# Soft-capped attention and an ELU feed-forward: the second half of q's two parts written by a transfer

## The edit

In the overlapped rounds after the first (heads 13 to 47), ScalarE writes q_his on the lower 64 partitions only, and VectorE q_los on the lower 64 only. Both now lie side by side in one tile, q_pair. After the first tanh and exp of a round ScalarE waits for q_los of the next head and issues one transfer, of both parts, from the lower to the upper 64 partitions (64 rows of 2 x 448 float32, 224 KB). TensorE waits for that transfer ahead of the next head's first scores. Head 12, the first overlapped one, is still written by the engines, and heads 0 to 11 stay as they were.

```diff
-        q_his = [sb(f"q_his{i}", [P, S], F32R) for i in range(2)]
-        q_los = [sb(f"q_los{i}", [P, S], F32R) for i in range(2)]
+        q_pair = [sb(f"q_pair{i}", [P, 2, S], F32R) for i in range(2)]
...
+        q_his = [q_pair[i][:, 0, :] for i in range(2)]
+        q_los = [q_pair[i][:, 1, :] for i in range(2)]
...
+        q_copied = [sem(f"q_copied{i}") for i in range(2)]
...
                     if n < H:
                         pe.wait_ge(q_doubled, n + 1)
+                    elif n == H:
+                        pe.wait_ge(q_hi_ready, n + 1)
                     else:
-                        pe.wait_ge(q_hi_ready, n + 1)
+                        pe.wait_ge(q_copied[i], 16 * ((n - H + 1) // 2))
...
                 last = nc.scalar.copy(q_his[i][0:D, :], turned[0:D, 0:S])
-                if n >= H:
+                if n == H:
                     last = nc.scalar.copy(q_his[i][D:P, :], turned[0:D, 0:S])
                 last.then_inc(q_hi_ready, 1)
+
+            def copy_q(n):
+
+                act.wait_ge(q_lo_ready, n + 1)
+                act.dma_start(q_pair[n % 2][D:P, :, :].bitcast(F32),
+                               q_pair[n % 2][0:D, :, :].bitcast(F32)).then_inc(q_copied[n % 2], 16)
...
                     soft_exp(2 * n)
+                    if n + 1 < TOTAL:
+                        copy_q(n + 1)
                     gap(b, plan[s][0])
...
-                for rows in (slice(0, D), slice(D, P)):
+                for rows in (slice(0, D), slice(D, P)) if n <= H else (slice(0, D),):
                     last = nc.vector.tensor_sub(q_los[i][rows, :], turned[0:D, 0:S],
                                                 q_his[i][0:D, :].bitcast(F32))
                 last.then_inc(q_lo_ready, 1)
```

## What the kernel has to compute

```python
# q, k, v: (4, 12, 448, 64) float32; w_in: (768, 2048); w_out: (2048, 768)
def attn(q, k, v, cap):
    scores = np.matmul(q, k.transpose(0, 1, 3, 2)) / np.sqrt(64)
    scores = cap * np.tanh(scores / cap)
    scores = scores - np.max(scores, axis=-1, keepdims=True)
    attn = np.exp(scores)
    attn = attn / (np.sum(attn, axis=-1, keepdims=True) + 1e-09)
    return np.matmul(attn, v)

x = attn(q, k, v, cap).transpose(0, 2, 1, 3).reshape(4 * 448, 768)
h = x @ w_in
g = np.where(h > 0.0, h, np.exp(np.minimum(h, 0.0)) - 1.0)
out = g @ w_out
```

## Where the time went without the edit

| what | us |
|---|---|
| median of 3 executions | 689.25 |
| the profiled execution's own time | 688.34 |
| its span in the profile | 686.5 |
| TensorE matmul (PE) busy | 667.3 (97%) |
| VectorE (DVE) busy | 545.6 (79%) |
| ScalarE (ACT) busy | 473.7 (69%) |
| GpSimd (POOL) busy | 65.5 (10%) |
| TensorE's granted clock | full speed, in all 40 slices |

### Its profile

One profiled execution on the slowest core, in us unless ns is written; L12 is line 12 of the kernel. 1 busy time (PEld: TensorE's weight loads), 2 busy tenths in 40 slices (PEclk: granted clock), 3 DMA queues, 4 the chain that ended last, 5 costly groups with the idle time before them and its releaser, 6 DMA issues.

```text
span 686.5 us, 9367 instructions
## 1 busy us (share of the span) xinstructions
PE 667.3 (97%) x3223; PEld 588.6 (86%) x3223; DVE 545.6 (79%) x876; ACT 473.7 (69%) x653; POOL 65.5 (10%) x99
## 2 busy tenths in 40 slices
PE   7999899999899999999999999999999999999997
PEld 5665798977889899999889999999999999999996
DVE  4898999999999999989899899999999885443000
ACT  6999699998988558888878657888888532331000
POOL 4423100011011000010111000001111100000000
PEclk9999999999999999999999999999999999999999
DMA  6355377787797759889766558889774527887663
GB/s 152 78 153 156 96 260 260 231 278 251 243 290 252 249 188 246 222 218 298 197 201 220 158 168 228 241 230 264 226 217 166 182 93 234 237 268 249 236 209 61
DMA packets 144575, 144.28 MB, mean 210 GB/s; under 512 B 93560, under 2 KB 118544, under 8 KB 138384
## 3 DMA queue, kind: packets, MB, share of 16 engines
q1 hardware_dynamic: 140368, 140.45, 68.2%
q0 software_dynamic: 2304, 2.89, 1.7%
q10 hardware_dynamic: 1856, 0.34, 0.3%
HBM read 112.90 MB, written 30.76 MB: 209 GB/s over the span
## 4 chain that ended last, share of the span: by engine, by line
PE 59%; issue 23%; DMA 9%; DVE 6%; ACT 2%; POOL 1%; SPq 0%; POOLq 0%; DVEq 0%; ACTq 0%
PE acc_ps L498 14%; PE acc_ps L499 14%; PE acc_ps L500 14%; PE o_ps L452 4%; DMA den_rows<-den_sb 4%; DMA recip_rows<-recip_compact 4%; PE s_ps L437 2%; PE s_ps L431 2%; PE o_ps L473 2%; PE o_ps L477 2%; DMA denom<-recip_rows 1%; POOL denom L1082 1%; DVE prob_lo L814 1%; DVE q_los L787 1%; DMA qk_nat<-in_k 1%
## 5 line engine op out<-in xcount | busy, mean ns | idle before, releaser
L498 PE MATMUL acc_ps<-x_hi,w_pair 128*128 128x448 f32 x379 | 139.4, 368 | 1.8 <-DVE e_sb L919 1.8
L498 PE MATMUL acc_ps<-g_hi,w_pair 128*128 128x448 f32 x384 | 140.7, 366 | 0.0
L499 PE MATMUL acc_ps<-g_lo,w_pair 128*128 128x448 f32 x384 | 140.5, 366 | 0.0
L500 PE MATMUL acc_ps<-g_hi,w_pair 128*128 128x448 f32 x384 | 140.2, 365 | 0.0
L499 PE MATMUL acc_ps<-x_lo,w_pair 128*128 128x448 f32 x379 | 138.7, 366 | 0.0
L500 PE MATMUL acc_ps<-x_hi,w_pair 128*128 128x448 f32 x379 | 138.5, 365 | 0.0
L661 ACT ACTIVATE prob<-s_ps,tanh_scale 112x896 f32<-112x896 f32 x78 | 78.3, 1004 | 22.8 <-PE s_ps L437 22.1
L664 ACT ACTIVATE prob<-prob,cap_sb 112x896 f32<-112x896 f32 x84 | 87.8, 1046 | 2.7
L717 ACT ACTIVATE e_sb<-acc_ps 128x448 f32<-128x448 f32 x64 | 34.6, 540 | 76.1 <-PE acc_ps L500 59.0
L814 DVE TENSOR_TENSOR prob_lo<-prob,prob_hi 112x896 fp32r<-112x896 f32 x72 | 78.0, 1084 | 1.6 <-ACT prob_hi L672 1.6
L498 PEld LDWEIGHTS acc_ps<-x_hi,w_pair 128*128 128x128 f32 x379 | 71.2, 188 | 9.3 <-DVE w_pair L939 2.9
(11 more groups left out here) (90 smaller groups left out, 1001.4 us busy)
## 6 DMA issues: line engine op xcount, KB each, us to landing
w_pair<-w_split SPq DMA_DIRECT2D x48, 768.0 KB, 5.5
w_pair<-w_split SPq DMA_DIRECT2D x36, 1024.0 KB, 5.3
w_split<-w_pair SPq DMA_DIRECT2D x16, 768.0 KB, 5.3
w_split<-w_pair SPq DMA_DIRECT2D x12, 1024.0 KB, 7.4
qk_nat<-in_q SPq DMA_DIRECT2D x72, 112.0 KB, 4.7
qk_nat<-in_k SPq DMA_DIRECT2D x70, 112.0 KB, 4.9
w_raw<-in_moe_w_in SPq DMA_DIRECT2D x16, 384.0 KB, 4.0
w_raw<-in_moe_w_out SPq DMA_DIRECT2D x12, 512.0 KB, 4.8
```

Source lines behind the costliest of these rows:

```text
L498: nc.tensor.matmul(acc[:, 0:S], wh, rows_hi(a), start=first and a == 0, stop=False)
L499: nc.tensor.matmul(acc[:, 0:S], wh, rows_lo(a), start=False, stop=False)
L500: last = nc.tensor.matmul(acc[:, 0:S], wl, rows_hi(a), start=False, stop=final and a == blocks[-1])
```

## Timing with the edit

Run time went up by 0.91%.

The changed kernel is slower: 696.0 us median (693.52 to 698.54) against 688.83 us for the kernel before, measured beside it; the ratio is 1.0091, interval 1.0072 to 1.0109. The forecast was 687.2 us, range 683 to 693.5.

What follows compares the result with a forecast made beforehand. The prediction took TensorE to bound the overlapped rounds almost everywhere. Its terms, -3 us before 190 us, -0.5 after and +1.5 for late copies, summed to -2 us: 687.2 us, range 683 to 693.5.

Steps and rivals of the forecast that it cites:

- TensorE bounds the overlapped rounds, and after 190 us at most 3 us can return: Overlapped rounds: TensorE busy 362.95 of 366 us from 190 to 556 us; 3 us credited before 190 us, 0.5 after.
- ScalarE wins nothing, since the issue costs it about 0.5 us: Overlapped rounds: a wait for q_lo and an issue of about 0.5 us replace ScalarE's 0.525 us copy; no gain.
- Slack of 9 us in a long round, 5 to 7 in short ones; landing near 4.8 us; a charge of 1.5 us: Before the next head's scores: most copies land within the slack; those that don't are charged 1.5 us.
- The strongest way to the other side: Copies take 6 to 8 us, some 20 short rounds wait 0.5 us, near 697 us; over 0.5% slower, chance 0.24.

## Afterwards

### Why the prediction was wrong

**The cause.** The change trades 35 ScalarE copies and 35 VectorE subtractions for 35 transfers of 224 KB on DMA engines that were already busy 70 to 82% of the time from 110 to 556 us. The saved work alone is worth 9.6 us (679.2 us with the upper halves left out, no second write and no transfer). The transfers give back 15.8 us and end the kernel at 696.0. The greater part of that follows the bytes: the same transfers into a spare tile, whose data no engine needs, cost 14.2 us over the kernel without them (695.1 us), and with 4 KB in place of 224 KB only 3 us (682.9 us), which is not clear of noise. With TensorE's wait kept, cutting 224 to 32 KB gives 7.1 us back (688.7 us). What is left of the cost at 32 KB, 8.7 us, goes at least in part with the wait itself, since scores that could start on results of the engines must now wait for a landing: TensorE still waits 6.4 us, and the clock halves at two of its pauses. In the changed kernel's own trace the lost time stands at TensorE's waits for the copy, 12.8 us, and at the half clock behind them, 5.5 us. But they can't be taken for the whole price: with that wait alone removed only 6.0 us came back. Each of these differences is uncertain by about 3 to 4 us.

**TensorE bounds the overlapped rounds, and after 190 us at most 3 us can return.** The terms taken from this reading were too small. The prediction credited 3 us before 190 us, for 11 rounds, and 0.5 us after it; the saved work gave 9.6. Only 9 of the 35 copies are issued before 190 us in the changed kernel. Compared matmul by matmul, the kernel with the upper halves left out is 5.6 us ahead where the kernel before stands at 190 us and 9.5 us ahead at the end, so 3.9 us came after 190 us, a little more than the bound. TensorE's pauses between its first feed-forward product and its last scores fall from 12.1 to 4.7 us when that work goes: most of its idle time was VectorE or ScalarE being late, so the idle time itself was the better estimate than a share of it.

**ScalarE wins nothing, since the issue costs it about 0.5 us.** Wrong. The queue's 0.47 us run beside ScalarE's own work: with the transfers into the spare tile, an issue stands at 489.22 us inside an exponential, and the next cast starts 0.03 us after that exponential ends. Waiting for q_lo cost nothing either (680.2 us with that wait alone, against 679.2 without it).

**Slack of 9 us in a long round, 5 to 7 in short ones; landing near 4.8 us; a charge of 1.5 us.** This term was mis-sized. The landing was read off transfers of half the size, at their median. The copies landed after 5.3 us in the median and 9.6 at most, and it is the tail that counts: five late copies stopped TensorE for 12.8 us, in pauses of up to 4.9 us. From its issue until TensorE came to the next scores a copy had 9.2 us in the median, as read, but only 2.7 to 5.0 us in six short rounds. The two with the least, 2.7 and 2.9 us, were issued 2.5 and 0.9 us after the exponential, because ScalarE waited for q_lo; they landed in 5.6 and 6.8 us. The other three late copies went out before the exponential had ended; they had 5.0, 4.8 and 7.8 us and took 5.8, 9.6 and 8.0 us to land. And the pauses had a second price that the forecast left out, 4.5 us of matmuls more at the half clock.

**The step that failed worst isn't in the sum:** the transfer was priced only by its own landing, and nothing was charged for what 8 MB more on the same DMA engines do to the other transfers. Each denominator makes four short hops by DMA and VectorE stands in order behind its return. With the transfers into the spare tile the median landing of the reciprocals' broadcast was 6.3 us against 4.7 without them, and VectorE's wait for it 22.2 us against 1.6; TensorE, which waits for no transfer there, stood 14.8 us for VectorE and ScalarE against 4.1. The Trainium skill says in "DMA: Bandwidth & Descriptors", section "Issuing engines are not separate DMA queues", that transfers started by the scalar, sync or gpsimd engine run on the same 16 DMA engines and interleave; this case agrees: the copies were alone on ScalarE's queue in the overlapped part, and GpSimd's reciprocals were slowed all the same. In the changed kernel itself VectorE waits only 2.4 us for reciprocals, and 6.6 us for gathered denominators. There TensorE's own wait seems to give them time, so that the two costs stand in for each other: with TensorE's wait removed alone, VectorE's wait for reciprocals rose to 13.6 us and the kernel took 690.1.

**The strongest way to the other side: TensorE waits 0.5 us in some 20 short rounds, near 697 us.** The size was met, by luck; the form was not. By its own terms, 10 us against the 3.5 credited, it comes to 695.8 us. What came was five waits, three of them 2.9 to 4.9 us with the slow clock at them, and slower reciprocals, against a saving nearly three times the one credited.

**What stays open.** That late reciprocals carry the traffic's cost to TensorE is read from the traces; no run freed the reciprocals alone from the traffic. Nor was it tried whether issuing the copy at a quieter moment helps, though a hint lies in two runs: with the transfer into a spare tile issued after the wait for q_lo the kernel took 690.1 us, without that wait, so earlier, 695.1.

### What to carry to other kernels

Moving work from an engine to a transfer isn't free because the engine issuing it is idle: where the DMA engines are already busy three quarters of the time, price the bytes against every small transfer that some engine waits for in order, and not only against the transfer's own deadline. Compare the deadline of each round with the longest landings seen in the trace, not with the median of smaller ones. And when TensorE has little idle time, ask who ended each piece of it: if other engines' lateness did, taking work off them can return most of it, here 7.4 of 12.1 us.

### What the runs showed of the hardware

The 224 KB copy between partitions landed in 2.6 us at best; the Trainium skill's formula in "SBUF — State Buffer", section "The DMA setup-cost knee", of about 2 us plus the bytes over 436 GB/s, gives 2.5 us, an estimate. The page's 436 GB/s is for all 16 ports and this copy has 64 partitions on each side, so the nearness to the best of 35 landings is no test of the formula. What wasn't expected is how far the landings stretch beside other traffic: 5.3 us in the median and 9.6 at most with 224 KB, and still 4.3 us in the median with 4 KB.

Three pauses of 2.9 to 4.9 us in TensorE's work each brought a stretch at the half clock in the kernel after, 0.50 of full speed with matmuls 0.37 us apart in place of 0.20. Shorter pauses don't tell so clearly: the traces of the kernel before and of the one with only the high part copied both have pauses of 0.8 and 2.3 us close together near 171 us, and the granted clock from 172 to 179 us is 1.00 in the first and 0.52 in the second.

An issue of 0.47 us on ScalarE's queue ran beside an exponential and did not hold ScalarE. A wait for its own last result ahead of the issue did: in the kernel with only the high part copied, 16.3 us in 27 waits.
